# Attention values by two passes over joined high and low halves, and row factors taken through memory

**Trace summary.** How to read it: one execution, slowest core, us unless ns; L and a number is a source line. 1 busy time by engine, 2 the same in 40 slices (tenths; PEclk the granted TensorE clock), 3 DMA queues, 4 the chain that set the end, 5 groups by cost and what they waited for, 6 DMA issues and landing times.

```text
span 1038.3 us, 17308 instructions
## 1 busy us (share of the span) xinstructions
PE 968.9 (93%) x5660; PEld 820.0 (79%) x5660; DVE 476.9 (46%) x1282; ACT 437.4 (42%) x1114; POOL 152.6 (15%) x145
## 2 busy tenths in 40 slices
PE   7999999999988899999999999999969989899896
PEld 4787787878876688888888888889967878788775
DVE  5666666666666743221131131112165663655642
ACT  5666666666664323210111111111146565565562
POOL 5424324233230000000000000000042011020000
PEclk9999999999999899999999999999987999989997
DMA  8544453454300132400000000000000011111111
GB/s 197 140 111 114 114 124 85 112 123 104 94 19 21 39 114 92 102 1 1 1 1 1 0 1 1 1 1 1 1 23 23 11 37 41 28 33 39 42 46 45
DMA packets 90531, 54.10 MB, mean 52 GB/s; under 512 B 67280, under 2 KB 75472, under 8 KB 90480
## 3 DMA queue, kind: packets, MB, share of 16 engines
q1 hardware_dynamic: 89280, 53.13, 19.8%
q10 hardware_dynamic: 1200, 0.30, 0.1%
HBM read 34.46 MB, written 4.79 MB: 38 GB/s over the span
## 4 chain that ended last, share of the span: by engine, by line
PE 84%; DVE 5%; issue 5%; POOL 2%; ACT 2%; DMA 1%; SPq 0%; DVEq 0%; POOLq 0%; ACTq 0%
PE slot L760 10%; PE slot L762 10%; PE slot L761 10%; PE ptp L804 7%; PE ptp L760 7%; PE ptp L762 7%; PE ptp L761 7%; PE slot L784 5%; PE O L760 4%; PE O L761 4%; PE O L762 4%; PE slot L785 4%; PE slot L889 3%; PE slot L855 2%; POOL cut L631 1%
## 5 line engine op out<-in xcount | busy, mean ns | idle before, releaser
L1099 ACT ACTIVATE Pb<-biased,row_min 64x576 f32<-64x576 f32 (+4 forms) x240 | 145.1, 605 | 156.9 <-DVE row_min L1355 155.0
L1241 ACT ACTIVATE hhi<-ptp 128x512 fp32r<-128x512 f32 (+1 forms) x80 | 44.4, 555 | 326.3 <-PE ptp L762 326.3
L1537 DVE SCALAR_TENSOR_TENSOR hlo<-ptp,hhi 128x512 fp32r<-128x512 f32 (+1 forms) x80 | 51.0, 637 | 282.7 <-ACT hhi L1241 282.7
L804 PE MATMUL ptp<-identf,Pb 128*128 128x128 f32 (+1 forms) x720 | 115.7, 270 | 22.3 <-issue 19.5
L1355 DVE CUSTOM_DVE_ANT_0 biased<-slot,ncum 64x576 f32<-64x576 f32 (+4 forms) x160 | 86.5, 541 | 102.8 <-PE slot L788 85.5
L1366 DVE TENSOR_TENSOR PTlo<-ptp,PThi 128x320 fp32r<-128x320 f32 (+4 forms) x240 | 116.4, 486 | 11.4 <-ACT PThi L1112 10.1
L784 PE MATMUL slot<-QK 128*128 128x288 f32 (+4 forms) x288 | 103.2, 363 | 18.5 <-DVE QK L1405 9.9
L761 PE MATMUL ptp<-ulo,w1hi 128*128 128x512 f32 (+1 forms) x320 | 118.5, 370 | 0.0
L762 PE MATMUL ptp<-uhi,w1lo 128*128 128x512 f32 (+1 forms) x320 | 118.5, 370 | 0.0
L760 PE MATMUL ptp<-uhi,w1hi 128*128 128x512 f32 (+1 forms) x320 | 118.4, 370 | 0.0
L760 PE MATMUL slot<-hhi,w2hi 128*128 128x512 f32 (+1 forms) x320 | 117.9, 368 | 0.3 <-DVE hlo L1537 0.3
(11 more groups left out here) (163 smaller groups left out, 1782.9 us busy)
## 6 DMA issues: line engine op xcount, KB each, us to landing
KX<-QK SPq DMA_DIRECT2D x48, 288.0 KB, 4.0
ncum<-neg_cum SPq DMA_DIRECT2D x32, 288.0 KB, 3.7
qkn<-in_q SPq DMA_DIRECT2D x32, 128.0 KB, 2.8
vn<-in_v SPq DMA_DIRECT2D x32, 128.0 KB, 3.3
w1raw<-in_moe_w_ch SPq DMA_DIRECT2D x16, 256.0 KB, 2.8
w2raw<-in_moe_w_ch SPq DMA_DIRECT2D x16, 256.0 KB, 3.1
out<-osb SPq DMA_DIRECT2D x16, 256.0 KB, 2.0
qkn<-in_k SPq DMA_DIRECT2D x30, 128.0 KB, 2.5
```

The lines of the kernel that those rows point to most:

```text
L804: last = pe.transpose(ptp[n % 2][:, j * w:(j + 1) * w], Pb[i][0:w, j * P:(j + 1) * P], identf[0:w, 0:w])
L1099: act.activation(Pb[i][0:w, 0:n], biased[0:w, m % 2, 0:n], ACT.Exp, bias=row_min[0:w, m % 10:m % 10 + 1], scale=-1.0, accum_out=row_sum[u] ...
L1241: act.activation(hhi[f % 2][:, 0:n], hidden_bank(c, f), ACT.Relu).then_inc(h_hi, 1)
L1537: dve.scalar_tensor_tensor(out=hlo[f % 2][:, 0:n], in0=hidden_bank(c, f), scalar=0.0, in1=hhi[f % 2][:, 0:n], op0=ALU.max, op1=ALU.subtrac ...
```

**Timings so far.**

| | us |
|---|---|
| median of 3 runs | 1048.7 (1048.5 to 1051.76) |
| the profiled execution's own time | 1041.02 |
| its span | 1038.3 |
| PE busy in the span | 968.9 (93%) |
| DVE busy | 476.9 (46%) |
| ACT busy | 437.4 (42%) |
| POOL (GpSimd) busy | 152.6 (15%) |
| share of PE in the chain that ended last | 84% |

**Task.**

```python
# attention, for each of 32 heads
cum = np.cumsum(np.maximum(s, 0.0), axis=-1)
bias = -(cum[:, :, :, None] - cum[:, :, None, :])
scores = np.matmul(q, k.transpose(0, 1, 3, 2)) / np.sqrt(D) + np.minimum(bias, 0.0)
scores = np.where(causal, -1e9, scores)
attn = np.exp(scores - scores.max(-1, keepdims=True))
attn = attn / (attn.sum(-1, keepdims=True) + 1e-09)
x = np.matmul(attn, v)                       # heads side by side: (4, 576, 512)
# residual block
u = x + (x.transpose(0, 2, 1) @ U @ V).transpose(0, 2, 1)
x = u + np.maximum(u @ w_ch1, 0.0) @ w_ch2
# four experts, two for each row, w from a softmax over the two gates
for e in range(4):
    a = causal_softmax((x @ wq[e]) @ (x @ wk[e]).transpose(0, 2, 1) / np.sqrt(64))
    out += chosen[e] * w[e] * (a @ (x @ wv[e]) @ wo[e])
```

**Modification.** V's high half and low half now fill the 128 columns of one stationary tile `Vhl` (head 0: high, low; head 1: low, high). Two passes are made, over the high and the low half of the probabilities, where three were made; so low x low is added too. The result's 64 lower or upper partitions hold the products with high V, the others those with low V. Each head has its own bank of O; the first 64 queries of a head go to spare columns of the transposes' bank, by two more matmuls behind the next head's first transpose. ACT copies the low-V half to `low_part`, DVE adds the halves into `summed`. The factor transpose, its cut and RB are gone: the queue of SP writes `inv` to memory and reads it back, repeated over 64 partitions a head, into `norm`. The multiplication by `norm` moves to POOL in phase A and stays on DVE in phase C. The constants for the zeros of V and for the selection are no longer made.

```diff
-    Vhi = [sb(f"Vhi{i}", [P, NT, 2, P], F32R) for i in range(2)]
-    Vlo = [sb(f"Vlo{i}", [P, NT, 2, P], F32R) for i in range(2)]
+
+    Vhl = [sb(f"Vhl{i}", [P, NT, 2, P], F32R) for i in range(2)]
+
+    summed = [sb(f"summed{i}", [P, S], F32) for i in range(2)]
+    low_part = sb("low_part", [P, S], F32)
     Pb = [sb(f"Pb{i}", [P, (i + 1) * P], F32) for i in range(NT)]
     burst = nc.alloc_sbuf_tensor_at("burst", [P, 512], BF16, offset=place["at"])
     biased = sb("biased", [P, 2, S], F32)
     row_min = sb("row_min", [P, 2 * NT], F32)
     row_sum = [sb(f"row_sum{i}", [P, 2 * NT], F32) for i in range(2)]
-    inv = sb("inv", [P, P], F32)
-    invT = sb("invT", [64, P], F32R)
-    sel = sb("sel", [64, NT, P], F32R)
+
+    inv = [sb(f"inv{i}", [P, 2, NT], F32) for i in range(2)]
     norm = sb("norm", [P, S], F32)
...
@@ -545,6 +550,23 @@
             load_v(1, 1, True)
             load_small()
 
+            def store_factors(ph, u, pair):
+
+                sp.wait_ge(ph.inverted, at(1, 1, pair))
+                hold(sp)
+                for h in range(2):
+                    sp.dma_start(factors_dram[u, h].rearrange("(t p) -> p t", p=P), inv[u][:, h, :],
+                                 allow_slow_non_contiguous=True).then_inc(ph.inv_stored, 16)
+
+            def load_norm(ph, u, pair, first=False):
+
+                sp.wait_ge(ph.inv_stored, at(32, 32, pair))
+                if not first:
+                    sp.wait_ge(ph.scaled, at(0, 1, pair))
+                hold(sp)
+                for h in range(2):
+                    sp.dma_start(norm[h * D:(h + 1) * D, :], factors_dram[u, h:h + 1, 0:S].to_broadcast([D, S])).then_inc(ph.norm_in, 16)
+
             def when_read(part, x, d):
                 c = units(phA, part, x)[0]
                 return phA.freed[c.bank], at(c.read, phA.per_bank[c.bank], d)
...
@@ -555,8 +577,13 @@
                 for u in range(2):
                     if more:
                         load_qk(at(u + 2, 2, d), u, at(u + 1, 2, d))
+                    if exists(d, u - 1):
+                        store_factors(phA, 1 - u, at(u - 1, 2, d))
                     if more or u == 0:
                         exchange_k(phA, 1 - u, kind, d)
+                    if exists(d, u - 1):
+                        load_norm(phA, 1 - u, at(u - 1, 2, d), kind == "first")
+                    if more or u == 0:
                         load_ncum(at(u + 1, 2, d), 0, when_read(kind, ("S", u, 0, NT - 1), d))
                     if more:
                         load_v(at(u + 2, 2, d), u)
@@ -564,6 +591,8 @@
                         load_ncum(at(u + 1, 2, d), 1, when_read(kind, ("S", u, 1, NT - 1), d))
 
             bodies(sp, phA, feed)
+            store_factors(phA, 1, 2 * BODIES_A - 1)
+            load_norm(phA, 1, 2 * BODIES_A - 1)
             for f in range(2, FT):
                 load_ffn(f)
 
...
@@ -591,9 +620,15 @@
                         store(c, d, x[1], at(-1, 1, d))
                     elif x[0] == "K" and x[2] == 1:
                         exchange_k(phC, x[1], kind, d)
+                    elif x[0] == "S" and x[2:] == (0, LAG) and exists(d, x[1] - 1):
+                        store_factors(phC, 1 - x[1], at(x[1] - 1, 2, d))
+                    elif x[0] == "S" and x[2:] == (0, NT - 1) and exists(d, x[1] - 1):
+                        load_norm(phC, 1 - x[1], at(x[1] - 1, 2, d), kind == "first")
 
             bodies(sp, phC, body_c)
-            for x, c in phC.plan["flush"][1:]:
+            store_factors(phC, 1, 2 * B - 1)
+            load_norm(phC, 1, 2 * B - 1)
+            for x, c in phC.plan["flush"]:
                 store(c, 0, x[1], B - 1)
             for t in range(NT):
                 sp.wait_ge(o_stored[t], 16 * B)
...
@@ -612,8 +647,8 @@
 
                 pool.wait_ge(ph.pv_done, at(-2, 2, pair))
 
-            dst = [t[u][:, :, :, :].rearrange("p t h c -> p t (h c)").rearrange("p t (a c) -> p t a c", c=D)[:, :, 0:4:3, :]
-                   for t in (Vhi, Vlo)]
+            quarters = Vhl[u][:, :, :, :].rearrange("p t h c -> p t (h c)").rearrange("p t (a c) -> p t a c", c=D)
+            dst = [quarters[:, :, 0:4:3, :], quarters[:, :, 1:3, :]]
             hold(pool)
             pool.tensor_copy(dst[0], src).then_inc(v_part, 1)
             return dst
...
-                        select_rows(0)
-                    elif kind != "last" or u == 0:
+                    if (kind, u) != ("first", 0) and (kind != "last" or u == 0):
                         cut_pair(kind, u, d)
+                    if exists(d, u - 2):
+                        scale_rows(at(u - 2, 2, d), u)
 
             def cut_pair(kind, u, d):
                 part, less = (kind, 0) if u else ("prologue", 0) if kind == "first" else ("middle", 1)
@@ -693,7 +711,17 @@
                 cut_qk(pool, at(u + 2, 2, d), 1 - u, at(96, 96, d) if u == 0 else at(144, 96, d),
                        at(c.end - less * phA.per, phA.per, d))
 
+            def scale_rows(pair, par):
+
+                pool.wait_ge(phA.o_done, at(2, 2, pair))
+                pool.wait_ge(phA.norm_in, at(32, 32, pair))
+                hold(pool)
+                pool.tensor_tensor(xTv[:, bass.ds(pair, 1), :], summed[par][:, :].rearrange("p (a n) -> p a n", a=1),
+                                   norm[:, :].rearrange("p (a n) -> p a n", a=1), ALU.mult).then_inc(phA.scaled, 1)
+
             bodies(pool, phA, values_a)
+            scale_rows(2 * BODIES_A - 2, 0)
+            scale_rows(2 * BODIES_A - 1, 1)
 
             pool.memset(U3hi[:, :, :].bitcast(F32), 0.0)
             pool.memset(U3lo[:, :, :].bitcast(F32), 0.0).then_inc(m_zero, 1)
...
@@ -803,7 +829,16 @@
             for j in range(i + 1):
                 last = pe.transpose(ptp[n % 2][:, j * w:(j + 1) * w], Pb[i][0:w, j * P:(j + 1) * P],
                                     identf[0:w, 0:w])
+            if n % NT == 0 and exists(d, m - LAG - 1):
+                last = pe_first_queries(pe, ph, d, (m - LAG) // NT - 1, ptp[n % 2])
             last.then_inc(ph.transposed, 1)
+
+        def pe_first_queries(pe, ph, d, g, bank):
+
+            u, h = (g // 2) % 2, g % 2
+            pe.wait_ge(ph.v_split, at(g // 2 + 1, 2, d))
+            pe.matmul(bank[:, FIRST], Vhl[u][:, 0, h, :], PThi[h][:, 0:TAIL], start=True, stop=False)
+            return pe.matmul(bank[:, FIRST], Vhl[u][:, 0, h, :], PTlo[h][:, 0:TAIL], start=False, stop=True)
 
         def pe_pv(pe, ph, d, g, tiles):
 
...
@@ -811,50 +846,25 @@
             u, h = (g // 2) % 2, g % 2
             if 0 in tiles:
                 pe.wait_ge(ph.pt_lo, at(5 * g + 5, 20, d))
-                pe.wait_ge(ph.v_split, at(g // 2 + 1, 2, d))
-                if h == 0 and exists(d, g - 1):
-
-                    pe.wait_ge(ph.o_done, at(g // 2, 2, d))
+                if exists(d, g - 2):
+
+                    pe.wait_ge(ph.o_done, at(g - 1, 4, d))
             for j in tiles:
-                for b, (lo, hi) in enumerate(((0, TAIL), (TAIL, S))):
-                    lo_ = max(lo, j * P)
-                    if lo_ >= hi:
-                        continue
-                    dst = O[:, b, 512 + lo_ - hi:512] if b == 0 else O[:, b, lo_ - lo:hi - lo]
-                    p = tuple(t[h][:, j * KSTEP + lo_:j * KSTEP + hi] for t in (PThi, PTlo))
-                    final = j == 0 if b == 0 else j == NT - 1
-                    last = product(pe, dst, (Vhi[u][:, j, h, :], Vlo[u][:, j, h, :]), p, h == 0 and j == 0,
-                                   h == 1 and final)
+                lo = max(TAIL, j * P)
+                out_ = O[:, h, lo - TAIL:S - TAIL]
+                for p in (PThi, PTlo):
+                    last = pe.matmul(out_, Vhl[u][:, j, h, :], p[h][:, j * KSTEP + lo:j * KSTEP + S],
+                                     start=j == 0 and p is PThi, stop=j == NT - 1 and p is PTlo)
             if NT - 1 in tiles:
                 last.then_inc(ph.pv_done, 1)
 
         def pe_after_scores(pe, ph, d, u, h, i):
 
             g = 2 * u + h
...
@@ -864,9 +874,9 @@
                     pe_pv(pe, ph, d, -2, PV_STEPS[2, m])
             if (2, LAG) in PV_STEPS:
                 pe_pv(pe, ph, d, -2, PV_STEPS[2, LAG])
+            pe.wait_ge(ph.pt_lo, 20 * d)
+            pe_first_queries(pe, ph, d, -1, ptp[0]).then_inc(ph.transposed, 1)
             pe_pv(pe, ph, d, -1, tuple(range(NT)))
-            pe_factor_rows(pe, ph, 2 * d).then_inc(ph.transposed, 1)
-            pe_broadcast(pe, ph, ph.plan["flush"][0][1], 0, 2 * d)
 
         @block.tensor
...
-               .then_inc(ph.pt_hi, 1)
-
-        def act_factor_rows(act, ph, count):
-
-
-            act.wait_ge(ph.transposed, count)
-            act.activation(invT[:, :], factor_rows[0:64, :], ACT.Copy).then_inc(ph.invT_hi, 1)
-
-        def act_broadcast(act, ph, c, d):
-
-            wait_filled(act, ph, c, d)
-            act.activation(two(norm[:, :]), slot_view(c), ACT.Copy).then_inc(ph.freed[c.bank], 1)
```

(135 more changed lines are left out.)

45 lines of the change are left out of this document (18 added, 27 removed).

**Predicted.** PE was taken as the limit in attention, before and after. 63 us from removed matmuls, less 14 for handoffs and 10 for phase ends, plus 3 from less setup: 42 us faster, 1007 us, range 985 to 1033.

**Effect.** The edit cost 5.6% of the run time.

The changed kernel takes 1106.97 us in the median (1106.0 to 1111.56) beside 1049.95 us before: 1.0556 times as long, interval 1.0519 to 1.0593. It is 57 us slower.

A forecast was written before the change was run, and what follows sets the result against it.

The forecast's parts named there:

- store and read to land in about 3.7 us: Factors through memory after the last addition: a store and a read of about 3.7 us, like ncum's, at attention phase ends.
- strongest contrary case: SP's queue waits for the slow store ahead of next pair's loads; 0.5 us longer a pair, 1061 us; slower had 0.09.
- the end of each attention phase: Store and read replace short PE, ACT and DVE steps there: 5 us lost each, 10 together.
- 241 matmuls of 1623 at 0.141 us each: Phase A's steady stretch, 13 pairs: removed passes, spreading products and transposes save PE 34 us, 2.6 a pair.
- 14 for handoffs: Less slack between PE, ACT and DVE in the attention pairs: 0.6 us a pair taken off, 14 us.
- phase A's saving to C's 8 pairs: Phase C has the same removals from PE for its 8 pairs, so 24 pairs give 63 us.
- added copies and additions: For each pair, ACT gains two 512-column copies (0.56 us each), DVE two additions (0.64 each), plus small ones.
- the work taken from PE: In each attention pair, one pass of three, six spreading products and the factor transposes removed: 2.6 us a pair.

**Why the prediction was wrong.**

**The main cause: the store of the factors, 1280 single fp32 values a pair of heads.** This is the step that failed first: the forecast took store and read to land in about 3.7 us, like a load of a pair's bias row (ncum), and counted them only at the two phase ends, 10 us in all, and at nothing in the pairs between. The store took 8.4 to 11 us, and in phase A it stood in every pair. With the store and the read left out (and the division by the row sums with them), and everything else of the change kept, the kernel took 1018.0 us; the store and the read therefore cost 89 of 1107 us. The rest of the change is 32 us faster than before; 89 less 32 is the loss of 57. With the same bytes written in pieces of 20 bytes instead of 4, in the same place of the same queue, it took 1035.5 us: 71 of the 89 us are the pieces. The store then landed in 1.5 us at the end of phase A and in 1.7 us in the median. The packet counts agree: 125,860 packets after, 35,329 more than before, 1472 for each of 24 pairs, and with the pieces of 20 bytes 1024 fewer a pair, which is 1280 single values less 256 pieces. The Trainium skill, page DMA: Bandwidth & Descriptors, section Rules for kernel authors, states that a transfer whose last dimension is not contiguous becomes one descriptor per element and asks to rearrange it; the trace agrees in the count, 1280 of the 1472 packets more a pair.

**How it reached the engines.** The forecast named this way, a slow store ahead of the next pair's loads in SP's queue, as the strongest contrary case, with 0.5 us a pair and 1061 us; the mechanism was the right one and its size was not: a pair of phase A was 1.4 us longer than before (19.9 us instead of 18.5) and 2.7 us longer than with pieces of 20 bytes (17.2), and in phase C those pieces gave back 28 us (315.2 to 287.6). SP's queue waited for every store, 24 times, 146 us in all, and the load of the next bias row stood behind that wait. Issuing that load ahead of the wait gave back 21 us and no more (1086.2 us), since the load, issued about 5 us after the store, now took 8.8 to 10.8 us itself where it was waited for. So this store held the transfers issued behind it even where no instruction waited for it.

**The end of a phase.** The forecast gave 5 us to the end of each attention phase. At the end of A the way from the last factors to the first product of the residual block grew from 9.6 to 26.6 us, 17 us: a store of 8.4 us, a read of 4.0, and 6.6 us of POOL's setup of the residual block. That setup ran during phase A before; since the multiplication moved to POOL, it stands behind the last multiplication, which the forecast did not ask. The move costs this without any transfer too: with the two passes alone, moving the multiplication to POOL made this way 7.4 us longer (8.9 to 16.3).

**A lower clock on top.** With the stalls PE stood still for some us in each pair. The windows view after, one of three stalls of over 3 us in the stretch from 60 to 300 us (window and its length, busy us and instructions of PE, of PE's weight loads, DVE, ACT and POOL, then granted clock, DMA share, GB/s):
```profile
190.00:192.00 2.00, 0.68 (x5) 0.27 (x3) 0.00 (x0) 0.00 (x0) 1.12 (x1) 1.00 0.95 167
192.00:194.00 2.00, 0.00 (x0) 0.00 (x0) 0.93 (x3) 0.14 (x1) 0.28 (x1) 0.58 1.03 277
194.00:196.00 2.00, 1.73 (x9) 1.76 (x10) 1.33 (x6) 2.00 (x7) 0.00 (x0) 0.50 1.17 236
196.00:200.00 4.00, 4.00 (x22) 3.49 (x21) 2.12 (x6) 2.29 (x7) 0.00 (x0) 0.50 0.24 17
200.00:204.00 4.00, 4.00 (x21) 3.37 (x19) 2.03 (x8) 1.78 (x5) 0.00 (x0) 0.68 0.32 67
204.00:208.00 4.00, 3.66 (x30) 3.01 (x30) 3.15 (x9) 2.75 (x10) 1.01 (x2) 1.00 0.81 81
```
PE has nothing to do from about 191 to 194 us; the granted clock falls from 1.00 to 0.50, the 1.2 GHz level, is 0.50 from 196 to 200 us while PE is fully busy again, and is back at 1.00 from 204 us. In the stretch from 60 to 300 us the mean was 0.92 after, 0.99 before. Without the store and the read it is 1.00 from 60 to 280 us, though PE was busy there for 192 of 220 us only, beside 183 in the changed kernel (clock 0.91): in that run no wait of PE was longer than 0.8 us. What the lower clock alone cost was not measured.

**The gain was too large as well.** The forecast priced 241 matmuls of 1623 at 0.141 us each and took PE's 229 busy us of 240 to mean that PE is the limit, 63 us less 14 for handoffs. With the store and the read left out the change is worth 32 us, and the two passes alone are worth nothing that can be measured (1051.7 us beside 1050.0). The step that failed here is the multiplication of an average by a count, which takes all of PE's saved time for time of the pair. In phase A a loop sets the pair: the last value product of a head, POOL's split of V and cut of the next Q and K (6.7 us), PE's seven steps from the first transposes to the next such product (11.7 us). PE's other three steps run beside POOL, and in the kernel before the two ways were level, 6.7 and 6.9 us. What is taken from PE in the three steps is hidden; in the seven steps the change without store and read saved 1.2 us (10.5 for 11.7), about the 1.3 us by which its pair became shorter (17.2 us for 18.5). A run that moved only the cut ahead of V's split, on the kernel with the two passes alone and the multiplication on POOL, fell from 1054.5 to 1040.4 us (1.0074 and 0.993 times their runs of before), a pair from 18.3 to 17.4 us. The Trainium skill, page Trainium Kernel Development and Optimization, section Performance Expectations, warns that matmul busy time is a bad metric for how close a kernel is to roofline, as matmuls are pipelined. Here, too, a busy time of 96% did not tell what the matmuls were worth: a seventh of them gone gave 1.3 us in a pair of 18.5, though for another reason, the loop.

**What phase C gained stays open.** The forecast scaled phase A's saving to C's 8 pairs, 21 us. In the profiles C is 281.5 us long without the store and the read, beside 283.9 before, and 293.6 with the two passes alone; PE's busy time in C fell by 13 us (244.0 to 230.6), while the granted clock went from 0.91 to 0.87 and PE's idle time from 40 to 50 us. But the profiled execution before was 9 us shorter than its median, at a higher clock (0.968) than those of 1049 us and more (0.950 to 0.956), so C may have gained up to some 11 us. What sets C's length was not tried.

**What held.** The durations of the added copies and additions, 0.59 and 0.69 us for 0.56 and 0.64, and the work taken from PE: without the store and the read PE was busy for 15.0 us a pair (192.2 us in 220 at 17.2 a pair) where it had been 17.7 (210.8 in 220 at 18.5), 2.7 us less for 2.6 forecast. The price of the matmuls was right; half of it did not lie on the loop.

**What to carry to other kernels.**

Price a transfer by its pieces before its bytes: a transposing store of single values from many partitions is neither small nor quick, and here it held what was queued behind it; write the natural layout, or keep such a transpose on an engine that has time. Before an operation is moved to another engine, see what stands behind it there. Before a busy engine is called the limit, follow the chain through one whole period and see which of its steps lie on the loop; only those are worth their price. A load that the next period needs should never stand behind a wait for something of this one.

**What the runs showed of the hardware.**

- The same 5 KB a pair took 8.4 to 11 us to land as 1280 pieces of 4 bytes and 1.7 us in the median (1.5 at the end of phase A) as 256 pieces of 20 bytes.
- A load of 288 KB that took 3.7 us in the median before landed after 8.8 to 10.8 us where it was issued some 5 us after such a store and waited for.
- The granted clock fell from 1.00 to 0.50 (1.2 GHz) when PE stood still from about 191 to 194 us, and was 1.00 again from 204 us. In the run without the store and the read, where no wait of PE was longer than 0.8 us, it stood at 1.00 from 60 to 280 us, with PE busy for 192 of these 220 us.
- The multiplication of 128x576 on DVE took 0.75 us with one operand in PSUM, and 1.28 us in the mean with both in SBUF beside POOL's cut, whose mean grew from 2.94 to 3.31 us; in phase C, with POOL mostly idle, the same operation took 0.76 us with both in SBUF. Which of the two holds the other up was not tried.
